# Routing the first eight of twelve token tiles inside the dense stage of an attention and mixture-of-experts kernel

## What was changed

Tiles 0 to 7 (two groups) are routed within steps 5 to 12 of the third group, and GpSimd scatters them, low and high, as soon as their rows are known. Tiles 8 to 11 are routed after the last step. Each phase counts its own ranks; the second starts from the counts of the first. The steps of the third group are written out instead of looped, the tiles are numbered by group (with the noise laid out to suit), and the overflow region grows from 18 to 20 tiles.

```diff
-    OVT = 18
+    OVT = 20
     SLOTS = OV0 + OVT * P
...
+                if group == GROUPS - 1:
+                    for f in range(FCH):
+                        step(group * FCH + f, f, group, f)
+                    break
...
         def tile_of(group, j):
 
-            return (j // 2) * SC + 2 * group + j % 2
+            return group * GT + j
...
+        EARLY = (GROUPS - 1) * GT
+        PHASES = (slice(0, EARLY), slice(EARLY, NT))
...
-            nc.gpsimd.iota(jump_i, pattern=[[-CAP, NE]], base=OV0 - CAP, channel_multiplier=0)
-            nc.gpsimd.iota(token_i, pattern=[[S, B], [1, SC]], base=0, channel_multiplier=SC)
-            nc.gpsimd.iota(step_i, pattern=[[P, NT]], base=CAP, channel_multiplier=0).then_inc(ident_ready, 1)
+            nc.gpsimd.iota(jump_i, pattern=[[0, NE]], base=OV0, channel_multiplier=0)
+            nc.gpsimd.iota(token_i.rearrange("p (g b j) -> p g b j", g=GROUPS, b=B), pattern=[[2, GROUPS], [S, B], [1, 2]],
+                           base=0, channel_multiplier=SC)
+            nc.gpsimd.iota(step_i, pattern=[[P, NT]], base=0, channel_multiplier=0).then_inc(ident_ready, 1)
...
             pool.wait_ge(zero_filled, 16 * 2 * BODIES)
+            def scatter_rows(t, slots, scattered):
+                nc.gpsimd.indirect_dma_start(
+                    out=x_sorted, out_offset=bass.IndirectOffsetOnAxis(ap=slots[:, t:t + 1], axis=0),
+                    in_=x1_all[:, t, :], in_offset=None, bounds_check=SLOTS - 1).then_inc(scattered, 16)
+
+            pool.wait_ge(x1_act, EARLY // 2)
+            pool.wait_ge(x1_dve, EARLY // 2)
+            pool.wait_ge(slots_ready, 2)
+            for t in range(EARLY):
+                scatter_rows(t, sl_lo, low_scattered)
+            for t in range(EARLY):
+                scatter_rows(t, sl_hi, high_scattered)
             pool.wait_ge(x1_act, NT // 2)
             pool.wait_ge(x1_dve, NT // 2)
-            pool.wait_ge(slots_ready, 1)
-            for t in range(NT):
-                nc.gpsimd.indirect_dma_start(
-                    out=x_sorted, out_offset=bass.IndirectOffsetOnAxis(ap=sl_lo[:, t:t + 1], axis=0),
-                    in_=x1_all[:, t, :], in_offset=None, bounds_check=SLOTS - 1).then_inc(low_scattered, 16)
-            pool.wait_ge(slots_ready, 2)
+            pool.wait_ge(slots_ready, 3)
+            for t in range(EARLY, NT):
+                scatter_rows(t, sl_lo, low_scattered)
+            pool.wait_ge(slots_ready, 4)
             pool.wait_ge(xs_loaded, 32)
-            for t in range(NT):
-                nc.gpsimd.indirect_dma_start(
-                    out=x_sorted, out_offset=bass.IndirectOffsetOnAxis(ap=sl_hi[:, t:t + 1], axis=0),
-                    in_=x1_all[:, t, :], in_offset=None, bounds_check=SLOTS - 1).then_inc(high_scattered, 16)
+            for t in range(EARLY, NT):
+                scatter_rows(t, sl_hi, high_scattered)
...
+            def decay(phase):
+                ts = PHASES[phase]
+                act.wait_ge(gate_abs, phase + 1)
+                nc.scalar.activation(g_e[:, ts, :], g_az[:, ts, :], ACT.Exp, scale=-1.0).then_inc(gate_exp, 1)
+
+            def soft_log(phase):
+                ts = PHASES[phase]
+                act.wait_ge(gate_u, phase + 1)
+                nc.scalar.activation(g_l[:, ts, :], g_u[:, ts, :], ACT.Ln).then_inc(gate_ln, 1)
+
+            def top_ratio(phase):
+                ts = PHASES[phase]
+                act.wait_ge(top_dif, phase + 1)
+                nc.scalar.activation(ex[:, ts], dif[:, ts], ACT.Exp).then_inc(top_exp, 1)
...
+                if group == GROUPS - 1:
+                    if f == 6:
+                        decay(0)
+                    if f == 7:
+                        soft_log(0)
+                    if f == 9:
+                        top_ratio(0)
...
+            decay(1)
+            soft_log(1)
+            top_ratio(1)
...
+            def rank(phase, ranks, totals):
+
+                ts = PHASES[phase]
+                first, n = ts.start, ts.stop - ts.start
+                pe.wait_ge(masks_ready, phase + 1)
+                pe.wait_ge(ident_ready, 4)
+                mm(banks[:, ranks, 0:n * NE], upper, m_both[:, ts, :].rearrange("p t e -> p (t e)"), start=True, stop=False)
+                for t in range(n - 1):
+                    later = n - 1 - t
+                    mm(banks[:, ranks, (t + 1) * NE:n * NE].rearrange("p (t e) -> p t e", e=NE), ones_bf,
+                       m_both[:, first + t:first + t + 1, :].to_broadcast([P, later, NE]), start=False, stop=t == n - 2)
+                products(banks[:, totals, 0:NE], [(ones_bf, m_both[:, first + t, :]) for t in range(n)]) \
+                    .then_inc(ranks_ready, 1)
...
+                if group == GROUPS - 1 and f == 10:
+                    pe.wait_ge(x1T_copied, EARLY)
+                    pe.wait_ge(gate_copied, EARLY)
+                    rank(0, 4, 5)
 
             over_moe1(pe, moe1_step)
+            pe.wait_ge(slots_ready, 2)
...
+            rank(1, 0, 1)
...
+            def spread(a, n):
+
+                return a.rearrange("p (t o) -> p t o", o=1).to_broadcast([P, n, NE])
+
+            def each(a, n):
+
+                return a[:, :].rearrange("p (o e) -> p o e", o=1).to_broadcast([P, n, NE])
+
+            def tables():
+                dve.wait_ge(ident_ready, 4)
+                nc.vector.tensor_copy(iota_f[:, :], iota_i[:, :])
+                nc.vector.tensor_copy(base_f[:, :], base_i[:, :])
+                nc.vector.tensor_copy(start_f[:, :], jump_i[:, :])
+                nc.vector.tensor_copy(x1_all[:, :, TOKEN], token_i[:, :])
+                nc.vector.memset(room, float(CAP))
+                link(nc.vector.tensor_copy(step_f[:, :], step_i[:, :]))
+
+            def magnitude(phase):
+                ts = PHASES[phase]
+                dve.wait_ge(gate_copied, ts.stop)
+                z = glog[:, ts, NE:2 * NE]
+                nc.vector.scalar_tensor_tensor(out=g_az[:, ts, :], in0=z, scalar=-1.0, in1=z, op0=ALU.mult,
+                                               op1=ALU.max).then_inc(gate_abs, 1)
+
+            def log_terms(phase):
+                ts = PHASES[phase]
+                dve.wait_ge(gate_exp, phase + 1)
+                nc.vector.tensor_scalar(g_u[:, ts, :], g_e[:, ts, :], 1.0, None, ALU.add).then_inc(gate_u, 1)
+                dve.wait_ge(gate_u, phase + 1)
+                link(nc.vector.scalar_tensor_tensor(out=g_c[:, ts, :], in0=g_u[:, ts, :], scalar=1.0, in1=g_e[:, ts, :],
+                                                    op0=ALU.subtract, op1=ALU.subtract))
+                link(nc.vector.reciprocal(g_ru[:, ts, :], g_u[:, ts, :]))
+                link(nc.vector.tensor_tensor(g_c[:, ts, :], g_c[:, ts, :], g_ru[:, ts, :], ALU.mult))
+
+            def noisy_gates(phase):
+                ts = PHASES[phase]
+                lg, z = glog[:, ts, 0:NE], glog[:, ts, NE:2 * NE]
+                dve.wait_ge(gate_ln, phase + 1)
+                link(nc.vector.tensor_tensor(g_sp[:, ts, :], g_l[:, ts, :], g_c[:, ts, :], ALU.subtract))
+                link(nc.vector.scalar_tensor_tensor(out=g_l[:, ts, :], in0=z, scalar=0.0, in1=g_sp[:, ts, :],
+                                                    op0=ALU.max, op1=ALU.add))
+                dve.wait_ge(small_loaded, 32)
+                link(nc.vector.tensor_tensor(g_sp[:, ts, :], g_l[:, ts, :], noise_sb[:, ts, :], ALU.mult))
+                link(nc.vector.tensor_tensor(noisy[:, ts, :], g_sp[:, ts, :], lg, ALU.add))
+
+            def top_two(phase):
+                ts = PHASES[phase]
+                for t in range(ts.start, ts.stop):
+                    last = nc.vector.max(top_v[:, t, :], noisy[:, t, :])
+                link(last)
+                for t in range(ts.start, ts.stop):
+                    last = nc.vector.max_index(top_i[:, t, :], top_v[:, t, :], noisy[:, t, :])
+                nc.vector.tensor_tensor(dif[:, ts], top_v[:, ts, 1], top_v[:, ts, 0], ALU.subtract).then_inc(top_dif, 1)
+                link(last)
+                link(nc.vector.tensor_copy(top_f[:, ts, :], top_i[:, ts, 0:2]))
+
+            def choice_masks(phase):
+                ts = PHASES[phase]
+                n = ts.stop - ts.start
+                nc.vector.tensor_tensor(lo_e[:, ts], top_f[:, ts, 0], top_f[:, ts, 1], ALU.min)
+                link(nc.vector.tensor_tensor(hi_e[:, ts], top_f[:, ts, 0], top_f[:, ts, 1], ALU.max))
+                eids = iota_f[:, 0:NE].rearrange("p (o e) -> p o e", o=1).to_broadcast([P, n, NE])
+                nc.vector.tensor_tensor(m_lo[:, ts, :], eids, spread(lo_e[:, ts], n), ALU.is_equal)
+                link(nc.vector.tensor_tensor(m_hi[:, ts, :], eids, spread(hi_e[:, ts], n), ALU.is_equal))
+                nc.vector.tensor_tensor(m_both[:, ts, :], m_lo[:, ts, :], m_hi[:, ts, :], ALU.add) \
+                    .then_inc(masks_ready, 1)
+
+            def weights(phase):
+                ts = PHASES[phase]
```

(144 more changed lines are left out.)

## What the kernel has to compute

```python
# 1. attention over 2 x 8 heads, 768 positions, width 64, masked to equal hash buckets
mask = q_bucket[:, :, :, None] == k_bucket[:, :, None, :]
scores = np.where(mask, scale * q @ k.T, -1000000000.0)
x = softmax(scores) @ v                      # laid out as 1536 tokens x 512
# 2. dense layer, 512 -> 2048 -> 512
h = x @ w_in
x = (h * np.clip(h + 3.0, 0.0, 6.0) / 6.0) @ w_out
# 3. eight experts, 512 -> 1024 -> 512, two for each token
noisy_logits = x @ w_gate + np.log1p(np.exp(x @ w_noise)) * noise
top2 = np.argpartition(-noisy_logits, 2, axis=1)[:, :2]
top2_w = softmax over the two chosen logits
for e in range(8):
    for k in range(2):
        mask = top2[:, k] == e
        h = np.maximum(x[mask] @ w1[e], 0.0)
        out[mask] += top2_w[mask, k, None] * (h @ w2[e])
```

## The kernel as it stood

| what | before |
|---|---|
| profiled execution, its own time | 896.07 us |
| span in the profile | 894.2 us |
| TensorE matmul busy | 824.1 us (92%) |
| VectorE busy | 523.0 us (58%) |
| ScalarE busy | 433.1 us (48%) |
| GpSimd busy | 287.3 us (32%) |
| mean granted TensorE clock | 0.967 |

### One profiled run, no edit

One profiled execution on the slowest core, in us unless ns is written; L12 is line 12 of the kernel. 1 busy time (PEld: TensorE's weight loads), 2 busy tenths in 40 slices (PEclk: granted clock), 3 DMA queues, 4 the chain that ended last, 5 costly groups with the idle time before them and its releaser, 6 DMA issues.

```text
span 894.2 us, 13786 instructions
## 1 busy us (share of the span) xinstructions
PE 824.1 (92%) x4600; PEld 760.8 (85%) x4600; DVE 523.0 (58%) x1021; ACT 433.1 (48%) x824; POOL 287.3 (32%) x369
## 2 busy tenths in 40 slices
PE   3999999999999999999999970499999999999994
PEld 2999999999978888888888860499999999999983
DVE  3999998999955447445634453246455554645520
ACT  1888888798855446444534430233343243333310
POOL 3788778886520000000000004412221413224131
PEclk7999999999999999999999995699999999999998
DMA  7797779776154344223222203674564746546020
GB/s 206 182 239 221 210 194 262 211 216 178 53 190 165 99 131 153 87 94 94 95 77 88 82 0 119 240 233 149 173 191 132 221 152 195 165 136 198 23 80 27
DMA packets 60104, 133.34 MB, mean 149 GB/s; under 512 B 9464, under 2 KB 12792, under 8 KB 60048
## 3 DMA queue, kind: packets, MB, share of 16 engines
q1 hardware_dynamic: 51552, 112.94, 42.9%
q0 software_dynamic: 7680, 18.18, 6.1%
q10 hardware_dynamic: 816, 1.50, 0.7%
HBM read 80.87 MB, written 27.40 MB: 121 GB/s over the span
## 4 chain that ended last, share of the span: by engine, by line
PE 90%; DMA 2%; DVE 2%; issue 1%; POOL 1%; ACTq 1%; ACT 1%; SPq 0%; POOLq 0%; DVEq 0%
PE banks L1056 80%; PE banks L1104 7%; PE banks L1310 1%; PE banks L1297 1%; POOL x_sorted L781 1%; ACTq L848 1%; DMA xs<-x_sorted 1%; DMA k_lm<-bits 0%; DMA wi_raw<-in_moe_w_in_dram 0%; DMA k_raw<-in_k_dram 0%; PE banks L1224 0%; DVE probs L1470 0%; DMA x_sorted<-x_all,sl_lo 0%; DVE pT_l L1415 0%; PE banks L1254 0%
## 5 line engine op out<-in xcount | busy, mean ns | idle before, releaser
L1056 PE MATMUL banks<-xT_h,experts 128*128 128x400 f32 x512 | 143.9, 346 | 1.2 <-DVE xT_l L1415 1.2
L1056 PE MATMUL banks<-hT_h,experts 128*128 128x400 f32 x448 | 120.1, 349 | 0.0
L781 POOL DMA_INDIRECT x_sorted<-x_all,sl_lo x12 | 12.0, 1004 | 289.0 <-DVE sl_hi L1680 285.6
L1470 DVE TENSOR_SCALAR_CACHE_REDUCE probs<-banks 128x768 f32<-128x768 f32 x96 | 91.9, 958 | 22.1 <-PE banks L1056 18.8
L800 POOL DMA_INDIRECT out_dram<-y_sb,put_at x32 | 41.4, 1293 | 187.1 <-DVE y_sb L1745 147.7
L877 ACT CAST pT_h<-banks 128x384 fp32r<-128x384 f32 x192 | 82.9, 485 | 35.3 <-PE banks L1104 35.0
L1007 ACT ACTIVATE hT_h<-banks 128x400 fp32r<-128x400 f32 x56 | 28.3, 505 | 147.8 <-PE banks L1056 147.8
L1415 DVE SCALAR_TENSOR_TENSOR pT_l<-banks,pT_h 128x384 fp32r<-128x384 f32 x192 | 97.1, 547 | 4.1 <-ACT pT_h L877 3.7
L868 ACT ACTIVATE probs<-probs,neg_max 128x768 f32<-128x768 f32 x96 | 91.2, 950 | 17.0 <-DVE probs L1470 15.4
L1056 PEld LDWEIGHTS banks<-xT_h,experts 128*128 128x128 f32 x512 | 96.0, 190 | 1.6 <-DVE xT_l L1415 1.5
L1702 DVE SCALAR_TENSOR_TENSOR hT_l<-banks,hT_h 128x400 fp32r<-128x400 f32 x56 | 32.2, 574 | 102.0 <-ACT hT_h L1007 102.0
(11 more groups left out here) (207 smaller groups left out, 1807.6 us busy)
## 6 DMA issues: line engine op xcount, KB each, us to landing
stage_all<-in_moe_w_dram SPq DMA_DIRECT2D x64, 512.0 KB, 3.9
wi_raw<-in_moe_w_in_dram SPq DMA_DIRECT2D x48, 256.0 KB, 2.9
wo_raw<-in_moe_w_out_dram SPq DMA_DIRECT2D x48, 256.0 KB, 2.7
x_sorted<-empty_row SPq DMA_DIRECT2D x7, 1548.0 KB, 6.7
xs<-x_sorted SPq DMA_DIRECT2D x16, 403.1 KB
k_hh<-k_pair_h SPq DMA_DIRECT2D x28, 192.0 KB
q_raw<-in_q_dram SPq DMA_DIRECT2D x8, 384.0 KB, 4.9
k_raw<-in_k_dram SPq DMA_DIRECT2D x8, 384.0 KB, 5.6
```

Of the source, the lines that this page charges most:

```text
L781: nc.gpsimd.indirect_dma_start(out=x_sorted, out_offset=bass.IndirectOffsetOnAxis(ap=sl_lo[:, t:t + 1], axis=0), in_=x1_all[:, t, :], in_o ...
L1056: ins = mm(o, lhsT, rhs, start=first and n == 0, stop=last and n == len(pairs) - 1)
L1470: nc.vector.tensor_scalar(probs[i].rearrange("p (h n) -> p h n", h=2), banks[:, g % 2 * 2:g % 2 * 2 + 2, 0:HALF], MASKED, None, ALU.min, A ...
```

## On the chip

Run time went down by 1.3%.

The changed kernel took 886.07 us (median of four runs, 884.34 to 886.89), against 897.51 us before in the same comparison: a ratio of 0.987, 95% interval 0.9849 to 0.9892.

A forecast was written before the change was run, and what follows sets the result against it. TensorE bounds the dense stage, then waits on the path through VectorE's routing, twelve GpSimd scatters and expert 0's row load. Scatters -10.3, routing -1, rank products +1: about -10.3 us, giving 887.2 us, range 884.5 to 890.5.

The forecast's parts named there:

- The scatters, 10.3 us: Between dense stage and experts, eight of twelve low GpSimd scatters leave the path, at 1.29 us each: 10.3 us saved.
- that landing: After the scatters: the landing of the last one, and the load behind it, stay on the path.
- The high scatters, left out of the sum: The sum counts only eight of the twelve low scatters; it has no term for the high ones.
- The routing, 1 us net: VectorE's routing after the gate logits: searches save 1.8 us, added operations take back most of 1 us; about 1 us net.
- The searches: VectorE's searches for maxima and positions go from twelve tiles to four, losing two thirds of 0.92 + 1.73 us: 1.8 us.
- small VectorE operations cost about as much with 32 elements as with 96: In VectorE's routing, operations other than the searches keep about their cost with 32 elements instead of 96.
- the added ones: In VectorE's routing, three small operations and a split one come in, 0.2 to 0.27 us each, most of 1 us.
- The wait for ScalarE: In the routing on the path, VectorE's wait for ScalarE's logarithm stays; no size given.
- The rank products, 1 us: Phase one's rank products enter TensorE's work inside the dense stage and cost about 1 us.
- Hiding: In the dense stage, VectorE's extra work fits the 24 us in which it was idle, perhaps with a short stall.
- The way to a slower kernel: Eight dense-stage steps each stall TensorE 1.8 us: 14.4 us lost, about 902 us; slower was given a chance of 0.03.
- 2 to 4 us more in a step: VectorE's extra work in a dense-stage step that holds early routing: 2 to 4 us.

## Looking back

### Why the prediction was right

The prediction said that taking eight scatters off the path between the dense stage and the experts would save 10.3 us, that shorter routing would save 1 us net, that rank products inside the dense stage would cost 1 us, and that the early routing would hide. It gave 887.2 us; the kernel took 886.07 us instead of 897.51. The main cause is the one it named: eight scatters of the lower experts left the path. With the early routing kept and all scatters moved back behind the dense stage, the kernel took 897.15 us, no different from before (ratio 1.0001, 0.9992 to 1.001); with only the eight scatters of the lower experts early, 885.31 us.

- **The scatters, 10.3 us: right.** On the path GpSimd starts one every 1.29 us, before and after. In the traces the eight cost 11.0 us of gap between dense stage and experts (41.8 us with all scatters late, 30.8 in the changed kernel). Of these, 10.6 us are the row of scatters itself, in which only the first start is further from the second (1.53 us); the rest is a first scatter 0.2 us later and a load of expert 0's rows 0.3 us longer. By time the eight were worth 11.8 us (897.15 against 885.31), but the two traces differ by 1.6 us of TensorE's clock too. GpSimd's busy time is not the transfer's: 0.98 us busy for a scatter, but the last one's data lands 2.91 us after its start. The Trainium skill says the same under "Perfetto Trace Analysis", section "DMA Instruction — SWDGE (GPSIMD)": the profiled end is when the last descriptor is written, not when the data has moved. The trace agrees, and that landing stayed on the path, as forecast.
- **The high scatters, left out of the sum: right.** Putting the early ones back behind the row load left 885.31 us.
- **The routing, 1 us net: too small.** The trace of the kernel with all scatters late puts it at 2.3 us of gap (44.1 us before, 41.8). The searches lost 1.63 us, as forecast nearly (1.8). The mis-sized step is the assumption that small VectorE operations cost about as much with 32 elements as with 96: one took 0.20 us instead of 0.27. From the end of the searches to the first scatter's issue the path took 6.19 us before and after: the shorter operations paid for the added ones in full, where most of 1 us was set aside for these. The wait for ScalarE, which the prediction said would stay, was not on the path before: VectorE was busy up to the searches. In the changed kernel 1.8 us of ScalarE stand there, 1.28 of them a table load, so that this part shrank by 0.45 us only, and five copies of 0.39 us in all had left it.
- **The rank products, 1 us: somewhat too large.** Sixteen took 0.4 us; the third group as a whole ended 0.6 us later against its start. Routing and rank products together, forecast to cancel, saved 2.2 us by time: of two kernels with 20 overflow tiles and all scatters late, the one with early routing took 897.15 us, the one without 899.32.
- **Hiding: right.** VectorE's work in the last 44 us of the dense stage rose from 19.5 to 31.4 us, and TensorE stayed busy for all of them. The way to a slower kernel, a stall in each of eight steps, did not come. The forecast of 2 to 4 us more in a step was too large: over eight steps that makes 16 to 32 us for 24 us that were free, and the rise was 11.9.
- **What it did not see: the larger overflow region.** Two more tiles of 128 rows look like memory that costs nothing. They tripled the last fill of the sorted buffer, 258 to 774 KB, which leaves just ahead of the dense stage's first weights. These land 5.1 to 5.3 us after their issue instead of 4.0, in every trace with 20 tiles. Alone, in the kernel before, the 20 tiles cost 2.0 us (ratio 1.0021, 1.0012 to 1.003). In the profiled executions before and after, the handover from attention to the dense stage lost 2.7 us: 1.1 us by the later start and 1.6 us by the clock, which fell to 0.50 after the longer idle time. This took back what the routing gave beyond its estimate, so that two errors nearly cancelled: that the total came so close is in part luck.

These two executions add up: 13.3 us less gap, 2.7 us lost at the handover, 0.6 us in the third group, 0.3 us in the experts: 9.7 us less span, as measured (894.2 to 884.5). The medians of the timed runs differ by 11.4 us; what makes these 1.7 us more is not shown.

One point stays open: what the two tiles cost in the changed kernel by time. With 18 tiles it took 885.37 us, only 0.7 us less, and four runs of each don't tell 0.7 from 2.0; on the same chip 20 tiles, with the early high scatters put back, took 885.31. The traces narrow it. The dense stage's output was first saved at 525.87 us with 18 tiles, at 525.90 with 20 tiles where the clock stayed at 1.00, and at 527.50 and 527.93 with 20 tiles where it fell. In the first two, the longer landing with 20 tiles was all but made up by an earlier issue of the load (245.10 against 246.22 us; why, is not shown), and the loss came with the clock. How often the clock falls, the timed runs do not say. With 23 tiles the kernel took 891.54 us, so the fill does sit on its path.

### What to carry to other kernels

Where a row of equal GpSimd transfers ends a gap, count the ones on the path and multiply by their start-to-start spacing; which of them move off it decides, not how much of the whole work moves. Fit the rest of the early work into a stage in which the bounding engine has all its time filled and the helpers have not. And look at every constant that a change drags along: a buffer's size sets a fill, a fill sits in a queue, and what is queued behind it may be on the path.

### What the hardware showed that was not expected

TensorE's clock at the handover differed between traces that look alike. Idle times of 1.55 and 1.61 us ahead of the dense stage left it at 1.00 (2.4 GHz). Of the four traces with 20 overflow tiles, idle for 2.68 to 2.88 us, three fell to about half (1.2 GHz) just behind, and one, with the longest of the four, did not; after 5.60 us, with 23 tiles, it was low from the first product. The Trainium skill, "TensorE: Matmul & The Clock Gate", section "Why this matters for your kernels", advises against longer idle gaps between bursts of products, as the engine goes back to its lower clock; the gap of 5.60 us agrees, and the four traces show that among gaps of nearly one length the length alone does not settle it. A fall cost 1.6 us over the next 456 products: 105.24 to 105.26 us in the three traces, 103.63 to 103.88 in the three in which the clock stayed.

A load behind a fill waits more than in proportion: the same 256 KB of weights landed after 4.0 us behind a fill of 258 KB, after 5.1 to 5.3 us behind 774 KB, and after 8.05 us (one trace) behind 1548 KB, each time with the same 384 KB write in between. The first 516 KB more cost 1.1 to 1.3 us, the next 774 KB 2.7 to 2.9.
